# First MLP of a fused kernel in units of 512 tokens, with its transposes, norm statistics and weight splits rearranged

## The chip, the core and the metric

The kernel runs on one core of a Trainium2 chip. A core has five engines that run their own instruction streams and meet by semaphores: TensorE (PE; its weight loads are listed apart as PEld), VectorE (DVE), ScalarE (ACT), GpSimd (POOL) and SyncE (SP), which issues most DMAs here. The metric is the device time of one launch in microseconds. Sums below are made against the span of one profiled execution, from its first to its last instruction.

## What is computed

Three layers in one launch, all in float32 from inputs in HBM:

```python
# 1. linear attention with a complex decay, 4 batches x 8 heads, 768 steps, head size 48
scale = min(|a|, 0.999) / (|a| + 1e-6);  a = (a_re + i a_im) * scale
S = a[t] * S + outer(k[t], v[t]);  y[t] = q[t] @ real(S)
# 2. gated MLP, x: 3072 tokens x 384
xn = x / sqrt(mean(x * x) + 1e-6) * rms_g
x1 = (silu(xn @ w_gate) * (xn @ w_val)) @ w_out          # 384 -> 1536 -> 384
# 3. max MLP
out = max(x1 @ w1, x1 @ w2, x1 @ w3) @ w_out2            # 384 -> 768 -> 384
```

The matrix products of layers 2 and 3 are each made of three products in a reduced float format (fp32r in the profile): every operand is split in a high half, rounded, and a low half, the rest, and hi·hi, hi·lo and lo·hi are added up in PSUM.

## The kernel before

**Two blocks.** `attention_and_mlp1` runs layers 1 and 2 together, `mlp2` then runs layer 3. The change leaves the work of `mlp2` alone.

**Units, periods and slots.** Layers 1 and 2 go in 12 units of 256 tokens (`UT`), of two groups of 128 tokens each. Every engine's program is written as a walk over periods (one for each unit) of 26 slots (`SLOTS`), 13 for each group; `part(u, ...)` emits what each engine does in each slot, by hand. An engine executes in its program's order, so an instruction that waits holds back all behind it on that engine.

**Attention.** The 13 slots of a group: three transposes by TensorE (`LOAD_Q`, `LOAD_K`, `LOAD_R`, L842), each copied from PSUM by ACT (L484); seven levels, in slots 4 to 10, in which TensorE multiplies (L863, the last one L858) and DVE then scales q and k for the next level (L713) and copies masked scores (L718), so that each level needs the one before it; the output (L873 to L892, ACT copies L499 to L507) and the state (L897, L727 to L733). Beside it `polar(u+1, slot)` prepares the decays of the next unit in some thirty DVE and ACT operations (L437 to L472, L590 to L698); two products of TensorE belong to it (L824, L825), whose results DVE and ACT turn into phases.

**First MLP.** Unit u-1 is normalised in period u (ACT squares L519, DVE adds L738 and L740, a product with ones on TensorE L906, then DVE and ACT on 128x256 values L743 to L760), split into `x_hi` and `x_lo` (L513, L765), and its products start in slot 13 (`PREP`) of period u. Each of 12 parts f of the inner size takes two slots: nine products for the gate, nine for the value (L918), then nine for the output of part f-2 (L933), each 256 columns wide. Between them ACT and DVE make silu, the product with the value, and its two halves (L527, L771, L531, L775). Gate and value share one PSUM bank, of which there are two in turn (`pG[:, f % 2]`). Thus unit 0's MLP runs from the middle of period 1 to the middle of period 2, and after the last attention slot one and a half units of MLP are left.

**Weights.** The three weight matrices of the first MLP are cut in 36 chunks of 128x384. From slot 8 of period 0 to the middle of period 1 ACT copies each chunk to its high half (L564) and POOL subtracts (L424). ACT waits for all three matrices before the first chunk. In slots with no MLP yet, `keep_clock(6)` issues small products on TensorE without use (L942).

**PSUM.** Eight banks: `pL` two (scores, output), `pW` two (transposes, phases), `pG` two (gate and value), `pO` two (output of the MLP, mean).

Of the kernel before, what the change touches and what calls it, by code (L numbers as in the profile page):

```python
# [20 lines left out]
B, H, S, D = 4, 8, 768, 48  # L21
DM, FF, FF2 = 384, 1536, 768
D2 = 2 * D
P = 128
# [11 lines left out]
UT2 = 512  # L36
UNITS2 = TOK // UT2
# [3 lines left out]
ROUND = 1.5 * 2.0 ** 23  # L41
PI = math.pi
# [3 lines left out]
V_SIGN, V_POWER, V_FLIP, V_DEN0, V_PROD, V_RECIP2, V_RECIP1, V_RECIP0, V_REST, V_RECIP3, V_RMEPS, V_CORR, V_RDEN0 = range(1, 14)  # L46
V_MAG, V_DEN, V_ERR, V_RDEN, V_RATIO, V_QK, V_THETA, V_DECAY, V_FRAC0, V_FRAC1, V_QDECAY, V_DIAG = range(14, 26)
V_ALL = V_DIAG
G_QCOS0, G_QSIN0, G_KCOS0, G_KSIN0, G_QCOS1, G_QSIN1, G_KCOS1, G_KSIN1 = range(1, 9)
G_ALL = G_KSIN1  # L50
A_SQRE, A_SQIM, A_ABS, A_SQRT, A_SQROOT, A_LOSS, A_ATAN, A_TURN0, A_TURN1, A_SIN, A_ABSFRAC, A_COS = range(1, 13)
A_ALL = A_COS
# [7 lines left out]
PREP = 13  # L60
BAND = P // 2
# [74 lines left out]
def attention_and_mlp1(nc, psum, shared, q, k, v, a_re, a_im, wg, wv, wo, rms_g, w1, w2, w3,  # L136
# [5 lines left out]
    with ExitStack() as mem:  # L142
# [8 lines left out]
        pL, pW, pG, pO = psum[:, 0:2, :], psum[:, 2:4, :], psum[:, 4:6, :], psum[:, 6:8, :]  # L151
# [4 lines left out]
        def row(n, rows=1):  # L156
# [19 lines left out]
        QK = shared.X[:, 1, :, :].rearrange("p c t -> p (c t)")  # L176
# [4 lines left out]
        gain = sb("gain", [P, KC])  # L181
        right_angle = sb("right_angle", [P, 1])

        X, X1 = shared.X[:, 0, :, :], sb("X1", [P, KC, UT])
        x_hi, x_lo = sb("x_hi", [P, KC, UT], f32r), sb("x_lo", [P, KC, UT], f32r)
        SG, HR = sb("SG", [P, 2, UT]), sb("HR", [P, 2, UT])
        h_hi, h_lo = sb("h_hi", [P, 2, UT], f32r), sb("h_lo", [P, 2, UT], f32r)
        R0, R1, R2 = (X1[:, n, :] for n in range(3))
        mean = pO[:, 1, UT:2 * UT]
# [3 lines left out]
        weights_in, w2_in = s1("weights_in"), s1("w2_in")  # L193
        chunk_hi, chunk_lo = s1("chunk_hi"), s1("chunk_lo")
        cleared = s1("cleared")
# [9 lines left out]
        squares, summed, mean_ready, norm, root, xh_done, xl_done = (  # L205
            s1(n) for n in ("squares", "summed", "mean_ready", "norm", "root", "xh_done", "xl_done"))
        gv_ready, silu_done, h_raw, hh_done, hl_done, out_acc = (
            s1(n) for n in ("gv_ready", "silu_done", "h_raw", "hh_done", "hl_done", "out_acc"))
        x1_copied, x1_out = s1("x1_copied"), shared.x1_out
        newton = s1("newton")  # L210
# [9 lines left out]
        def split_chunks(period, slot):  # L220


            if not isinstance(period, int):
                return []
            if period in (0, 1):
                at, n_slots = period * SLOTS + slot - 8, SLOTS + PREP - 9
                if 0 <= at < n_slots:
                    return [(n, *chunks[n]) for n in range(at * len(chunks) // n_slots, (at + 1) * len(chunks) // n_slots)]
            if period == UNITS and PREP <= slot < PREP + NB2:
                return [(len(chunks) + slot - PREP, *chunks2[slot - PREP])]  # L230
            return []

# [24 lines left out]
        def mlp_step(engine, slot):  # L257

            m = slot - PREP
            f, second = divmod(m, 2)
            if engine == "pe":
                return [("value" if second else "gate", f)] * (0 <= f < NF) + \
                       [("out12" if second else "out0", f - 2)] * (2 <= f < NF + 2)
            if m == 2 * NF + 4:
                return [("end", None)]
            return [("combine", f - 1)] * (not second and 1 <= f <= NF) + \
                   [("split", f - 1)] * (second and 1 <= f <= NF)
# [889 lines left out]
```

## Time and profile before

| | us |
|---|---|
| median of 3 runs (1371.44 to 1376.84) | 1375.88 |
| the profiled execution, its own time | 1376.3 |
| its span, first to last instruction | 1374.5 |
| PE busy | 1273.3 (93%) |
| DVE busy | 901.9 (66%) |
| ACT busy | 595.1 (43%) |
| POOL busy | 161.3 (12%) |
| mean granted TensorE clock | 0.975 |

The profiled execution lies 0.4 us above the median, and 1.8 us of it lie outside its span. Products on TensorE are pipelined: the listed duration of one reaches over the start of the next, so what a product costs is the distance from its start to the next one's start. In rows of the timeline the columns are start in us, duration in us, engine, line and operation, and in brackets the idle time ahead of it with what ended it.

### The profile page before, as it was taken

The numbers are of one execution on the slowest core, as the hardware profiler recorded it, in microseconds if no ns is written. First come the engines' busy times: TensorE is split into PE (matmuls) and PEld (weight loads), VectorE is DVE, ScalarE is ACT, GpSimd is POOL, SyncE is SP. The second block draws the span as 40 slices with busy tenths as digits, with TensorE's granted clock in tenths as the row PEclk, the third lists the DMA queues.
The fourth block names the chain that finished last, engine by engine and source line by source line (L and its number), as shares of the span: only waits on it lengthen the run. The fifth ranks groups of instructions, "written<-read, shape, count | busy, mean of one in ns | idle before, by whom it ended". The sixth has DMA issues, their size and how long they took to land. (4 is left out here: it accounts for less than half of the span.)

```text
span 1374.5 us, 30960 instructions
## 1 busy us (share of the span) xinstructions
PE 1273.3 (93%) x13032; PEld 1158.1 (84%) x13032; DVE 901.9 (66%) x1318; ACT 595.1 (43%) x1082; POOL 161.3 (12%) x210
## 2 busy tenths in 40 slices
PE   0889899999999999999999999999999999999999
PEld 0778788888988888888888888889999788888888
DVE  6676977979697796979879796976544333223222
ACT  2445346465354645545565653544334222122122
POOL 0153411111011111001111110111000000000000
PEclk9989999999999999999999999999999999999999
DMA  4603012120211212011121203001310210111000
GB/s 87 222 21 75 6 26 54 33 62 19 50 33 37 53 38 57 19 43 36 41 53 42 53 19 69 15 13 31 110 39 27 70 46 11 37 46 36 12 23 23
DMA packets 158538, 61.37 MB, mean 45 GB/s; under 512 B 127424, under 2 KB 156480, under 8 KB 158400
## 3 DMA queue, kind: packets, MB, share of 16 engines
q1 hardware_dynamic: 154944, 54.67, 16.1%
q10 hardware_dynamic: 3456, 4.72, 0.9%
q8 instruction: 103, 1.69, 0.5%
q14 instruction: 35, 0.29, 0.1%
HBM read 45.22 MB, written 14.16 MB: 43 GB/s over the span
## 5 line engine op out<-in xcount | busy, mean ns | idle before, releaser
L863 PEld LDWEIGHTS psum<-QK_T 96*64 96x64 f32 x4608 | 153.1, 143 | 75.2 <-DVE QK_T L713 49.3
L863 PE MATMUL psum<-QK_T 96*64 96x32 f32 x4608 | 169.3, 228 | 41.4 <-DVE QK_T L713 41.3
L1113 PE MATMUL psum<-wg_hi,w_hi 128*128 128x512 f32 x648 | 201.0, 391 | 3.2 <-DVE wg_hi L1078 3.2
L1113 PEld LDWEIGHTS psum<-wg_hi,w_hi 128*128 128x128 f32 x648 | 122.3, 189 | 28.6 <-DVE wg_hi L1078 3.4
L1084 DVE TENSOR_TENSOR max<-max,psum 128x512 f32<-128x512 f32 x36 | 24.8, 688 | 176.2 <-ACT max L1047 176.2
L918 PE MATMUL psum<-x_hi,wg_hi 128*128 128x256 f32 x432 | 134.9, 312 | 0.3 <-DVE x_lo L765 0.2
L918 PE MATMUL psum<-x_hi,wv_hi 128*128 128x256 f32 x432 | 131.8, 305 | 0.0
L933 PE MATMUL psum<-h_hi,wo_hi 128*128 128x256 f32 x432 | 127.9, 296 | 1.7 <-DVE h_lo L775 1.4
L1113 PE MATMUL psum<-wg_hi,w_lo 128*128 128x512 f32 x324 | 126.6, 391 | 0.0
L933 PE MATMUL psum<-h_lo,wo_hi 128*128 128x256 f32 x432 | 124.6, 288 | 0.0
L933 PE MATMUL psum<-h_hi,wo_lo 128*128 128x256 f32 x432 | 123.8, 287 | 0.0
L918 PE MATMUL psum<-x_lo,wg_hi 128*128 128x256 f32 x432 | 123.6, 286 | 0.0
L918 PE MATMUL psum<-x_hi,wg_lo 128*128 128x256 f32 x432 | 123.6, 286 | 0.0
L918 PE MATMUL psum<-x_hi,wv_lo 128*128 128x256 f32 x432 | 123.4, 286 | 0.0
L918 PE MATMUL psum<-x_lo,wv_hi 128*128 128x256 f32 x432 | 122.6, 284 | 0.0
L713 DVE TENSOR_TENSOR QK_T<-QK_T,work 96x1024 f32<-96x1024 f32 x72 | 93.7, 1302 | 41.1 <-PE psum L863 41.1
L415 POOL TENSOR_TENSOR work<-RT 96x512 f32<-96x512 f32 x24 | 28.7, 1198 | 742.8 <-ACT RT L484 742.8
L527 ACT ACTIVATE SG<-psum 128x256 f32<-128x256 f32 x144 | 54.6, 379 | 136.4 <-PE psum L918 135.9
L713 DVE TENSOR_TENSOR QK_T<-QK_T,TOT 96x1024 f32<-96x1024 f32 (+1 forms) x72 | 84.4, 1172 | 39.7 <-PE psum L863 33.6
L775 DVE TENSOR_TENSOR h_lo<-HR,h_hi 128x256 fp32r<-128x256 f32 x144 | 71.4, 496 | 40.1 <-ACT h_hi L531 40.1
L771 DVE TENSOR_TENSOR HR<-SG,psum 128x256 f32<-128x256 f32 x144 | 58.6, 407 | 54.0 <-ACT SG L527 54.0
L842 PE MATMUL psum<-eye,work 128*96 128x128 f32 x576 | 75.0, 273 | 14.4 <-ACT QK_T L484 8.2
(143 smaller groups left out, 2914.0 us busy)
## 6 DMA issues: line engine op xcount, KB each, us to landing
work<-in_a_re SPq DMA_DIRECT2D x24, 192.0 KB, 3.1
work<-in_a_im SPq DMA_DIRECT2D x24, 192.0 KB, 3.6
work<-in_q SPq DMA_DIRECT2D x24, 192.0 KB, 4.0
work<-in_k SPq DMA_DIRECT2D x24, 192.0 KB, 3.9
work<-in_v SPq DMA_DIRECT2D x24, 192.0 KB, 4.0
y_dram<-Y SPq DMA_DIRECT2D x48, 96.0 KB, 2.1
X<-y_dram SPq DMA_DIRECT2D x12, 384.0 KB, 3.5
x_dram<-X SPq DMA_DIRECT2D x12, 384.0 KB, 2.5
```

What stands on the lines that cost most here:

```text
L415: tt(TOT[l + 1].rearrange("p h n -> p (h n)"), tot[:, :, 0], tot[:, :, 1], ALU.mult).then_inc(totals, 1)
L527: nc.scalar.activation(SG[:, f % 2, :], pG[:, f % 2, 0:UT], ACT.Silu).then_inc(silu_done, 1)
L713: tt(qk, qk, totals_of_other_half(l, sides_needed(g, l)), ALU.mult).then_inc(scaled, 1)
L771: tt(HR[:, f % 2, :], SG[:, f % 2, :], pG[:, f % 2, UT:2 * UT], ALU.mult).then_inc(h_raw, 1)
L775: tt(h_lo[:, f % 2, :], HR[:, f % 2, :], h_hi[:, f % 2, :].bitcast(f32), ALU.subtract).then_inc(hl_done, 1)
L842: last_ = nc.tensor.transpose(pW[0:D2, h // 4, (h % 4) * P:(h % 4 + 1) * P], src, eye[:])
L863: m = mm(pL[cols, l % 2, h * HALF:(h + 1) * HALF].rearrange("p (n x) -> p n x", x=x), KT[:, h, cols], QT[:, h, cols].rearrange("p (n two x ...
L918: m = mm(pG[:, f % 2, o:o + UT], w[:, c, cols], x[:, c, :], start=(n == 0), stop=(n == 3 * KC - 1))
L933: m = mm(o, w[:, f, cols], x[:, f % 2, :], start=(f == 0 and n == 0 and c != 1), stop=(f == NF - 1 and n == 2), skip_group_check=True)
L1084: tt(M[:, j % 2, :], M[:, j % 2, :], pH[:, 3 * (j % 2) + 1, :], ALU.max).then_inc(max_done, 1)
L1113: m = mm(pH[:, 3 * (j % 2) + b, :], w, x[:, c, :], start=(n == 0), stop=(n == 3 * KC - 1))
```

## The change

- The first MLP runs in 6 units of 512 tokens (`WIDE`), each over a cycle of 52 slots, from slot 13 of period 2i+2. Its products are 512 columns wide, 27 for each part f in the order gate f, value f, output f-1, and are dealt out to slots by a table (`SHARES`). Gate and value have one bank each (`pG`, `pV`), not in turn. The output takes three banks.
- The transposes go in halves of four heads over three banks (`pL` two, `pW` one), each half with its own copy by ACT. `pW` is one bank now and also takes the phases, the mean, the scale and the state product.
- The norm: DVE's two adds are gone. TensorE multiplies the squares (stationary) with one column of ones, so that the mean comes out as 128x2 values with tokens in rows; root, reciprocal and Newton step work on these 128x2 values; ACT spreads the result over a diagonal (two 128x128 operations) and one product with ones brings it to 128x256.
- Weights' low halves: TensorE forms raw - hi in PSUM (`eye` x raw in float32, minus `eye` x hi in fp32r) and ACT copies it out; POOL's subtractions are gone. One chunk a slot in slots 4 to 11 and 17 to 24 of periods 0 and 1 and 4 to 7 of period 2. The matrices are loaded before the second unit's inputs and have a semaphore each. `keep_clock(4)` stands in slots of periods 0 and 1 without a chunk.
- DVE and ACT steps of `polar` and of the rotation change order and slot; `DIAG` moves from slot 24 to 20. DVE's wait for the constants moves behind the first `polar`. The gain comes as a contiguous array.

The core of the diff:

```diff
-        pL, pW, pG, pO = psum[:, 0:2, :], psum[:, 2:4, :], psum[:, 4:6, :], psum[:, 6:8, :]
+        pL, pW, pG, pV, pO = psum[:, 0:2, :], psum[:, 2, :], psum[:, 3, :], psum[:, 4, :], psum[:, 5:8, :]
...
+WT = 2 * UT
+WIDE = TOK // WT
+CYCLE = 2 * 26
+GROUP = 3 * KC
+KEEP = 4
+SPLITS, at = {}, 0
+for period, slot, count in [(u, n, 1) for u in (0, 1) for n in (*range(4, 12), *range(17, 25))] + [(2, n, 1) for n in range(4, 8)]:
+    SPLITS[period, slot] = (at, count)
+    at += count
+SHARES = (5, 6, 6, 8, 8, 9, 4, 5, 7, 4, 3, 5, 6)
...
+        order = [("gate", 0), ("value", 0)] + [(kind, f) for f in range(1, NF) for kind, f in (("gate", f), ("value", f), ("out", f - 1))] + [("out", NF - 1)]
+        products = [(kind, f, n) for kind, f in order for n in range(GROUP)]
...
+        def wide_unit(u, slot):
+            return divmod(u * SLOTS + slot - 2 * SLOTS - PREP, CYCLE)
...
             def load_x(u):
                 wait_nop(sp, y_out, 32 * TPU * (u + 1))
-                wait_nop(sp, norm, NV * u)
-                wait_nop(sp, xl_done, u)
-                sp.dma_start(X[:], y_dram[:, bass.ds(u * UT, UT)].rearrange("(c p) t -> p c t", p=P)).then_inc(x_in, 16)
+                wait_nop(sp, xl_done, KC * (u // 2))
+                wait_nop(sp, x1_out, 32 * (u // 2 - 1))
+                sp.dma_start(X[:, u % 2, :, :], y_dram[:, bass.ds(u * UT, UT)].rearrange("(c p) t -> p c t", p=P)).then_inc(x_in, 16)
...
             load_v(0, 0, 0)
+            for n, (raw, w) in enumerate(((shared.wg_raw, wg), (shared.wv_raw, wv), (shared.wo_raw, wo))):
+                sp.dma_start(raw[:], w.rearrange("(c p) n -> p c n", p=P)).then_inc(weights_in[n], 16)
             load_a(0, 1, 1)
             load_qk(0, 1, 1)
-            for raw, w in ((shared.wg_raw, wg), (shared.wv_raw, wv), (shared.wo_raw, wo)):
-                sp.dma_start(raw[:], w.rearrange("(c p) n -> p c n", p=P)).then_inc(weights_in, 16)
...
-                    for n, raw, hi, lo in split_chunks(u, slot):
-                        if n < len(chunks):
-                            pool.wait_ge(chunk_hi, n + 1)
-                            tt(lo, raw, hi.bitcast(f32), ALU.subtract).then_inc(chunk_lo, 1)
...
+                    for half in range(2):
+                        n = 2 * stage_no + half
+                        act.wait_ge(tr_ready, n_tr(g) + n + 1)
+                        nc.scalar.activation(dst[:, half * H // 2:(half + 1) * H // 2, :].rearrange("p h t -> p (h t)"),
+                                             bank(n)[0:D2, :], ACT.Copy).then_inc(tr_copied, 1)
...
+            def weights(period, slot):
+                for n in split_chunks(period, slot):
+                    raw, hi, lo = chunks[n]
+                    if n % 12 == 0:
+                        act.wait_ge(weights_in[n // 12], 16)
+                    nc.scalar.activation(hi, raw, ACT.Copy).then_inc(chunk_hi, 1)
+                    for m in [n - 1] * (n > 0) + [n] * (n == len(chunks) - 1):
+                        act.wait_ge(chunk_diff, m + 1)
+                        nc.scalar.activation(chunks[m][2], chunk_psum(m), ACT.Copy).then_inc(chunk_lo, 1)
...
-                    tt(X1[:, 0, :], X1[:, 0, :], X1[:, 1, :], ALU.add).then_inc(summed, 1)
-                    dve.wait_ge(summed, 2 * u + 1)
-                    tt(X1[:, 0, :], X1[:, 0, :], X1[:, 2, :], ALU.add).then_inc(summed, 1)
...
+                if slot == 5 and 1 <= u <= UNITS:
+                    pe.wait_ge(squares, u)
+                    pe.wait_ge(tr_copied, n_tr(min(TPU * u, TPU * UNITS - 1)) + 6)
+                    for t in range(TPU):
+                        for c in range(KC):
+                            m = mm(mean[:, t:t + 1], X1[:, c, t * P:(t + 1) * P], ones[:, 0:1], start=(c == 0), stop=(c == KC - 1))
+                    m.then_inc(mean_ready, 1)
+                if slot == 9 and 1 <= u <= UNITS:
+                    pe.wait_ge(spread_done, TPU * u)
+                    mm(scale, ones[:], spread, start=True, stop=True).then_inc(scale_ready, 1)
...
+                        o, hi, lo = (pG, wg_hi, wg_lo) if kind == "gate" else (pV, wv_hi, wv_lo)
+                        if n == 0:
+                            wait(pe, silu_done if kind == "gate" else h_raw, NF * i + f)
...
+            def weights(period, slot):
+                for n in split_chunks(period, slot):
+                    raw, hi, lo = chunks[n]
+                    if n == 0:
+                        pe.wait_ge(minus_done, 1)
+                    pe.wait_ge(chunk_hi, n + 1)
+                    wait(pe, chunk_lo, n - 2)
+                    mm(chunk_psum(n), eye[:], raw, start=True, stop=False)
+                    mm(chunk_psum(n), minus_eye[:], hi, start=False, stop=True).then_inc(chunk_diff, 1)
```

## Rows read from the trace of the kernel before

**Rows 1.** Stretches: length, busy of PE, PEld, DVE, ACT, POOL, then PEclk, DMA share, GB/s.

```profile
0.00:42.90 42.90, 7.88 (x24) 4.78 (x24) 23.75 (x28) 14.30 (x16) 1.83 (x6) 1.00 0.37 73
42.90:81.20 38.30, 34.62 (x444) 32.83 (x445) 24.64 (x32) 15.23 (x27) 12.26 (x13) 0.96 0.62 212
81.20:128.40 47.20, 41.23 (x470) 37.37 (x469) 37.89 (x37) 21.20 (x39) 22.42 (x22) 0.89 0.11 22
128.40:173.50 45.10, 37.65 (x464) 35.10 (x463) 35.81 (x39) 20.61 (x39) 20.55 (x22) 0.92 0.19 41
173.50:1005.70 832.20, 791.38 (x9731) 729.27 (x9731) 661.81 (x995) 428.19 (x786) 104.26 (x147) 0.97 0.18 41
1005.70:1072.20 66.50, 61.53 (x503) 60.45 (x502) 30.49 (x61) 28.81 (x60) 0.00 (x0) 1.00 0.13 40
1072.20:1374.50 302.30, 299.06 (x1404) 258.28 (x1404) 87.47 (x131) 66.74 (x118) 0.00 (x0) 0.99 0.10 33
```

**Rows 2.** The chain that ended last: one unit's products in the second MLP.

```profile
1123.64 36.76 PE psum L1113 x162
```

**Rows 3.** Timeline of PE: products of 256 columns behind a level; then 27 on.

```profile
990.26 0.39 PE L918 MATMUL psum<-x_hi,wv_hi 128*128 128x256 f32 x1
990.48 0.28 PE L918 MATMUL psum<-x_lo,wv_hi 128*128 128x256 f32 x1
...
1008.39 0.28 PE L918 MATMUL psum<-x_hi,wg_hi 128*128 128x256 f32 x1
...
1011.63 0.29 PE L918 MATMUL psum<-x_hi,wg_hi 128*128 128x256 f32 x1
```

**Rows 4.** Timeline of period 0: levels at full pace, then ACT's wait for the weights.

```profile
55.52 1.12 PE L863 MATMUL psum<-QK_T 96*64 96x32 f32 x32
56.58 1.60 PE L942 MATMUL psum<-tri,ones 128*128 128x128 f32 x12
58.11 1.12 PE L863 MATMUL psum<-QK_T 96*64 96x32 f32 x32
...
71.66 1.35 ACT L564 ACTIVATE wg_hi<-wg_raw 128x384 fp32r<-128x384 f32 x3 [15.34 <-DMA wo_raw<-in_moe_w_out]
```

**Rows 5.** DMA issues: the last weight matrix, KB, us from issue to landing.

```profile
wo_raw<-in_moe_w_out SPq DMA_DIRECT2D x1, 2304.0 KB, 20.7
```

**Rows 6.** Timeline, second half of period 0: L713 beside POOL's subtractions, and alone.

```profile
91.15 5.10 DVE L713 TENSOR_TENSOR QK_T<-QK_T,RT 96x1024 f32<-96x1024 f32 x1
...
103.00 1.22 DVE L713 TENSOR_TENSOR QK_T<-QK_T,work 96x1024 f32<-96x1024 f32 x1 [1.50 <-PE psum L863]
```

**Rows 7.** Groups from 128.4 to 173.5 us: busy, mean ns of one, idle before.

```profile
L713 DVE TENSOR_TENSOR QK_T<-QK_T,work 96x1024 f32<-96x1024 f32 x3 | 8.4, 2811 | 0.4 <-PE psum L863 0.4
```

**Rows 8.** Timeline of PE: a level at the lower clock, two float32 products at the higher.

```profile
101.02 1.92 PE L863 MATMUL psum<-QK_T 96*64 96x32 f32 x32
...
106.52 0.81 PE L825 MATMUL psum<-work,last 128*128 128x384 f32 x2
```

**Rows 9.** Timeline of the preamble: DVE's start, first products, ACT's start on unit 1.

```profile
9.91 0.96 DVE L590 SCALAR_TENSOR_TENSOR work<-work 128x768 int32<-128x768 int32 x1 [8.51 <-DMA gain<-in_moe_rms_g]
...
30.26 1.62 PE L824 MATMUL psum<-work,tri 128*128 128x384 f32 x2 [30.26 <-DVE work L650]
...
46.65 0.84 ACT L437 ACTIVATE work<-work 128x768 f32<-128x768 f32 x1 [0.84 <-DVE work L698]
```

**Rows 10.** Waits of PE from 213 to 967 us: total, times, longest.

```profile
PE psum L863 <- DVE QK_T L713: 27.1, 28, 1.5
```

**Rows 11.** Groups by line and form of the whole run, columns as in rows 7.

```profile
L775 DVE TENSOR_TENSOR h_lo<-HR,h_hi 128x256 fp32r<-128x256 f32 x144 | 71.4, 496 | 40.1 <-ACT h_hi L531 40.1
L771 DVE TENSOR_TENSOR HR<-SG,psum 128x256 f32<-128x256 f32 x144 | 58.6, 407 | 54.0 <-ACT SG L527 54.0
L1088 DVE TENSOR_TENSOR wv_hi<-max,wg_lo 128x512 fp32r<-128x512 f32 x36 | 24.9, 693 | 25.2 <-ACT wg_lo L1051 25.2
L746 DVE RECIPROCAL X<-X 128x256 f32<-128x256 f32 x12 | 20.9, 1742 | 0.0
```

More of the change, by code:

```diff
@@ L220, in split_chunks, with split_chunks2 @@
         def split_chunks(period, slot):
[L223 to L228, printed above, removed]
+            first, count = SPLITS.get((period, slot), (0, 0))
+            return list(range(first, first + count))
+        def split_chunks2(period, slot):
             if period == UNITS and PREP <= slot < PREP + NB2:
@@ L254, in sides_needed @@
             return (0, 1)
[L257 to L269, printed above, removed]
@@ new lines, in attention_and_mlp1, with slot_of @@
+        products = [(kind, f, n) for kind, f in order for n in range(GROUP)]
+        last_product = {(kind, f): GROUP * at + GROUP - 1 for at, (kind, f) in enumerate(order)}
+        shares = [SHARES[(slot + PREP) % 13] for slot in range(CYCLE)]
+        ends = [sum(shares[:slot + 1]) for slot in range(CYCLE)]
+        slot_of_product = [next(slot for slot, end in enumerate(ends) if at * ends[-1] < end * len(products)) for at in range(len(products))]
+        def slot_of(product):
+            return slot_of_product[product]
@@ new lines, in wide_unit, with mlp_steps @@
+        def wide_unit(u, slot):
+            return divmod(u * SLOTS + slot - 2 * SLOTS - PREP, CYCLE)
+        def mlp_steps(u, slot):
+            i, m = wide_unit(u, slot)
+            steps = []
+            for n, at in ((i, m), (i - 1, m + CYCLE)):
+                if 0 <= n < WIDE:
+                    for f in range(NF):
+                        steps += [("silu", n, f)] * (slot_of(last_product["gate", f]) + AFTER_GATE == at)
+                        steps += [("mult", n, f)] * (slot_of(last_product["value", f]) + AFTER_VALUE == at)
+                        steps += [("split", n, f)] * (slot_of(last_product["value", f]) + AFTER_MULT == at)
+                    steps += [("end", n, at - CYCLE - 1)] * (CYCLE < at <= CYCLE + KC)
+            return steps
@@ L282, in first_of_batch @@
+        def periods(part):
+            for u in range(UNITS + 3):
+                part(u, attention=u < UNITS, polar=u < UNITS - 1, norm=1 <= u <= UNITS)
         def first_of_batch(g):
@@ L560, in part @@
+                    weights(u, slot)
+                    for n, raw, hi, lo in split_chunks2(u, slot):
                         if n == len(chunks):
```

508 lines of the change are left out of this document (254 added, 254 removed).

## Prediction

> **What bounds the kernel now.** I read the busy time by stretches first, then the waits of PE, then the timeline where a wait stood. The stretches [rows 1] cut the run in four parts.
>
> - The preamble, to 42.9 us: PE is nearly empty, DVE and ACT make the first unit's decays.
> - A lead without MLP, 42.9 to 173.5 us: three half periods of 38.3, 47.2 and 45.1 us. PE is listed busy, but much of that is `keep_clock`; the chain is attention's own.
> - The covered part, 173.5 to 1005.7 us: attention and MLP together in 10.5 periods, 832.2 / 10.5 = 79.26 us each. PE is busy 95% here and DVE 80%: TensorE's work is the bound, with small holes.
> - The rest: 66.5 us for one and a half units of MLP, then 302.3 us of second MLP, in which the chain that ended last lies on PE almost alone [rows 2].
>
> So a change pays if it takes TensorE time, or its holes, out of the covered part, and costs if it leaves TensorE uncovered for longer. This change does both.
>
> **512 columns instead of 256.** At the higher clock 27 products of 256 columns, a whole part f, go from 1008.39 to 1011.63 us, 0.120 us each, with nothing between them [rows 3]. In the second MLP 162 products of 512 columns take 36.76 us, 0.2269 each [rows 2]. The first MLP has 12 x 324 = 3888 products of 256 or 1944 of 512: 466.6 against 441.1 us, 25.5 us saved, 2.12 us for each unit of 256 tokens, which then costs 36.76 us of PE. The first product behind a level costs 0.22 instead of 0.12 us (990.26 to 990.48) whatever its width [rows 3], so these seams neither gain nor lose.
>
> **The MLP starts one period later.** Unit 0 of 512 tokens needs both of its halves and starts in slot 13 of period 2, where unit 0 of 256 started in slot 13 of period 1. The lead grows from three half periods to five, the covered part shrinks from 10.5 to 9.5 periods, and 2.5 instead of 1.5 units of 256 stand uncovered behind attention. No work is added by that, but PE waits on the level chain in two more half periods.
>
> How long is a half period without MLP? The three of now carry things that the change removes:
>
> - First, 38.3 us: ACT waited 15.3 us for the last weight matrix and then rounded three chunks in 1.35 us ahead of the copy that the output needs [rows 4]; with the hand-overs behind it I take 1.8 us off, which gives 36.5. The loads move ahead of the second unit's inputs and are issued near 13 us; with 20.7 us to landing [rows 5] they are there by 34, before slot 4.
> - Second, 47.2 us: DVE's operations with two inputs from SBUF are stretched beside POOL's subtractions, L713 from 1.22 to 5.10 us at worst [rows 6]. Over this half's operations I add up 10.8 us beyond the same lines' usual lengths, 7.6 of them on the seven L713; 36.4 remains.
> - Third, 45.1 us: 6.9 us of such excess, most of it on three L713 at 2.81 us in the mean [rows 7], and 2 us for the norm on DVE; 36.2 remains.
>
> The Trainium skill says why (SBUF — State Buffer, "SBUF: two separate sides"): DVE and GpSimd share one port pair, locked for a whole instruction. Reckoned by that lock alone, 36 subtractions of some 1.04 us could give back up to 37 us; the traced excess is 17.7, and it is what my sum uses.
>
> The new work in these slots: a chunk costs PE a float32 and an fp32r product of 384 columns, about 0.65 + 0.18 = 0.83 us, after the pair L825 of the same width, listed at 0.81 us with its end reaching over the next start [rows 8], and the width's share of 0.227; ACT has a copy in, 0.45 each in the three of 1.35 us [rows 4], and one out, about 0.5. Both lie beside DVE: a level repeats every 2.59 us [rows 4], set by DVE's L713, L718 and one step of `polar`, while PE needs 1.2 + 0.83 and a seam. I cost them at nothing in the slots; without that cover, 36 x 0.83 = 30 us would be the bill. ACT and PE now wait for each other in every such slot, so that allowance is small rather than none.
>
> Sum of the lead: the preamble 42.9 - 1.7 (DVE no longer waits at 9.91 for the constants, and could begin at some 8.2, when ACT's squares are there [rows 9]) + 0.5 for one rotation step ahead of q = 41.7; plus 36.5 + 36.4 + 36.2 + 36.4 + 36.2 = 181.7, the last two taken as repeats; 223.4, rounded to **224 us** against 173.5. That is 50.5 us later, for one period of 79.3 us less in the covered part.
>
> **The covered period.** From 79.26 comes off the 2.12. The holes: from 213 to 967 us PE waited 27.1 us for L713 [rows 10], 2.9 us in each of 9.5 periods, and with the small waits on transposes some 3.9. And the clock: its mean is 0.97 [rows 1], 0.03 x 79 = 2.4 us a period. So 6.3 us stand open. DVE, which makes most holes, loses per period 6 x (2 x 0.496 + 2 x 0.407 - 0.693 - 0.687) = 2.5 us by larger tiles, and some 4 us by the norm on 128x2 values (the reciprocal alone is 1.74, the two adds and four Newton steps the rest) [rows 11]: a tenth of its 66 us. ACT gains by larger tiles about what it loses by half copies. PE gets 0.4 us more of norm (six one-column products and one of 256 float32 columns for two such of now). On the other side gate and value lose their second bank: gate f+1 waits for silu f, with value f and output f-1 between, 4 us of PE; value f+1 likewise. A DVE or ACT queue later than 4 us shows there. Between a gain of 5.9 and a loss of 1.5 us a period I take a gain of 1.5, nearer to the low end, since the level chain itself is unchanged. New period: 79.26 - 2.12 - 1.5 = 75.64; 9.5 of them 718.6 us.
>
> **Behind attention.** 66.5 + 36.76 for one more unit, - 1.5 x 2.12 for the better rate of the others, + 0.6 for a third copy at the end = 100.7 us. The old 66.5 us exceed the 58.3 of one and a half units' products by 8 us, which hold the last unit's norm and the hand-over to the second MLP; I keep them, though the norm now has two hand-overs more and the same 13 slots to fit in. The second MLP keeps 302.3.
>
> **Sum.** 224 + 718.6 + 100.7 + 302.3 = 1345.6 us of span; with 1.8 outside it 1347.4, forecast **1348 us**, against 1376.3 of the profiled execution (0.4 above the median of 1375.88). As differences: +50.5 lead, -113.6 covered part, +34.2 behind.
>
> **Rivals.**
>
> 1. *The lead runs at the lower clock* (14%). Now `keep_clock(6)` fills each level slot with 1.6 us of products [rows 4], and even so the mean clock of the second half was 0.89 [rows 1]. The change leaves 0.83 us of chunk products there, or `keep_clock(4)`, and nothing from slot 8 of period 2. At the lower clock L863 takes 1.92 instead of 1.12 us [rows 8], and a float32 pair 1.62 [rows 9], so a chunk some 1.75: with seams 4.0 us a slot against 2.6: TensorE then sets the pace. Thirty level slots x 1.35 = 40 us: **1388, slower**. It decides from about 26 us on, if two thirds of the level slots are slow. For it: 0.89. Against: in the half period before it, without the long L713 of 5.10 us that left PE empty [rows 6], the mean was 0.96 [rows 1]. The Trainium skill (TensorE: Matmul & The Clock Gate, "What's actually happening") has the half rate as the default and activity as what releases it; by that rule the thinner lead is the likelier to stay slow, which is why this rival has its chance.
> 2. *Single banks and shared `pW` turn into waits* (13%). Gate waits for silu behind ACT's eight diagonal copies and table loads, the scale product on PE for ACT. The period loses 1.5 instead of gaining 1.5: 9.5 x 3 = 28.5, 1347.4 + 28.5, **1376, no change**. Against: 4 us of slack.
> 3. *The holes close* (17%). The hand order fits; the gain of 1.5 becomes 3.6, 9.5 x 2.1 = 20 us more: **1328**.
> 4. *The 512 columns bring only half of their 25.5 us among the small products, or the early weight loads hold up the second unit's inputs* (6%): about **1360**. The inputs are issued when the first phases are asked for, near 30 us, and first used at 46.65 [rows 9]; the weights should have landed by 34.
> 5. The forecast itself 50%, with 1334 to 1364 by its unknown terms.
>
> **How the numbers follow.** The likeliest time is 1348. For 8 in 10 the range must reach the closed holes below and the no-change case above: **1320 to 1386**. Left out are most of rival 1 and the tails. Half a per cent, 6.9 us, is about what a measurement of this kernel can tell from no change. Below 1369 lie the forecast, rivals 3 and 4, and little else: faster 0.72. Rival 2 and part of 1 lie within 0.5%: 0.12. The rest of 1, with a bad rival 2, is slower: 0.16.
>
> **What would show each step.** Products of 512 columns 0.227 us apart in the first MLP. The first of them at 224 us; if at 250 or later with a mean clock under 0.85 in the lead, rival 1. L713 at 1.22 us throughout the lead. Between corresponding output copies (L507) in the covered part 75.6 us; if PE waits for silu or for the product with the value appear, rival 2. From the last output copy to the second MLP 101 us; a wait of PE for the norm of the last unit over 4 us would be a term that I left out. The forecast is wrong if the two added half periods take much over 36 us each, since nothing else in the sum is as large and as untested: each us there counts twice, and each us in the covered period 9.5 times.

## The result, and the profile after

| | before | after |
|---|---|---|
| median, us (13 executions each, one chip) | 1374.82 | 1364.03 |
| lowest and highest | 1370.21, 1377.42 | 1353.44, 1371.16 |
| time after / time before | | 0.9927, 95% interval [0.9909, 0.9946] |
| span of the profiled execution | 1374.5 | 1362.2 |

Faster by 0.73%, where 2.0% was forecast. The page of the changed kernel, its busy line and the clock in 40 slices of 34 us:

```profile
PE 1284.9 (94%) x11032; PEld 1039.4 (76%) x11032; DVE 822.9 (60%) x1156; ACT 576.8 (42%) x1072; POOL 98.8 (7%) x174
PEclk9896895999999999999999999999999999999999
```

VectorE has lost 79 us and GpSimd 62 us against the table of before. The dips of the clock, 6 and 5, lie in slices 4 and 7, in the lead. Cut into stretches at the copies of the output, the first one from 36.00 us, where no copy lies (columns as in [rows 1]; the granted clock is the first number behind POOL's):

```profile
36.00:71.00 35.00, 28.05 (x339) 22.82 (x338) 25.43 (x34) 22.94 (x45) 4.27 (x7) 0.90 0.15 29
71.00:109.30 38.30, 33.72 (x376) 26.33 (x376) 26.34 (x34) 22.22 (x46) 4.91 (x7) 0.90 0.13 27
109.30:156.00 46.70, 42.99 (x382) 34.54 (x382) 26.50 (x39) 21.05 (x46) 4.18 (x7) 0.68 0.18 39
156.00:191.40 35.40, 30.76 (x376) 23.97 (x376) 26.03 (x34) 22.06 (x45) 4.91 (x7) 1.00 0.14 29
191.40:237.00 45.60, 38.01 (x346) 30.52 (x347) 28.26 (x40) 18.88 (x41) 4.39 (x7) 0.60 0.19 40
237.00:955.70 718.70, 707.92 (x7380) 561.53 (x7380) 547.36 (x770) 357.50 (x670) 74.29 (x133) 0.99 0.18 43
955.70:1059.70 104.00, 97.89 (x423) 77.85 (x421) 33.53 (x53) 35.00 (x57) 0.00 (x0) 1.00 0.10 32
1059.70:1362.20 302.50, 299.22 (x1404) 258.44 (x1404) 87.40 (x131) 66.68 (x118) 0.00 (x0) 0.99 0.10 34
```

From 36.00 us to the fifth copy 201.0 us pass, and the two long stretches have a clock of 0.68 and 0.60. The first product of the first MLP starts at 240.38 us. Behind 50 us the clock was at its lower level in three stretches of the lead, with full speed between them:

```profile
101.30:118.40 17.10, 15.99 (x100) 13.67 (x99) 5.25 (x11) 4.91 (x10) 0.00 (x0) 0.50 0.28 65
118.40:128.60 10.20, 8.29 (x111) 7.16 (x110) 4.45 (x6) 10.17 (x22) 4.18 (x7) 1.00 0.33 67
128.60:149.10 20.50, 20.12 (x158) 14.82 (x158) 12.96 (x20) 6.61 (x16) 0.00 (x0) 0.50 0.00 1
149.10:200.30 51.20, 42.40 (x501) 33.53 (x501) 36.61 (x49) 29.68 (x58) 4.91 (x7) 1.00 0.23 49
200.30:241.30 41.00, 36.30 (x320) 29.31 (x319) 26.57 (x38) 16.17 (x37) 4.39 (x7) 0.50 0.07 15
```

The time goes with the clock from one execution to the next too: of the 13, the fastest (1353.44 us) has a mean clock of 0.977 and the slowest (1371.16) one of 0.958.

The half periods of the forecast run from first transpose to first transpose, as the cuts of [rows 1] do. In the changed kernel these transposes (L896) start at 41.36, 74.47, 115.53, 159.44 and 194.81 us. Cut like this, and with the rest set against the forecast:

| part | forecast | measured |
|---|---|---|
| preamble, to the first transpose | 41.7 | 41.4 |
| half period 1 | 36.5 | 33.1 |
| half period 2 | 36.4 | 41.1 |
| half period 3 | 36.2 | 43.9 |
| half period 4 | 36.4 | 35.4 |
| half period 5, to the first MLP's products | 36.2 | 45.6 |
| these six together | 223.4, rounded to 224 | 240.4 |
| covered part | 718.6 (9.5 x 75.64) | 715.3 (9.5 x 75.3) |
| behind attention | 100.7 | 104.0 |
| second MLP | 302.3 | 302.5 |
| span | 1345.6 | 1362.2 |

Of the miss of 16.6 us 16.4 are the lead's; the covered part and the part behind attention cancel. Level slots with a chunk in the timeline of PE, in half period 3, first before the clock fell at 128.6 us and then behind it:

```profile
126.03 0.91 PE L1010 MATMUL psum<-wv_raw,eye 128*128 128x384 f32 x2 [1.01 <-ACT wv_hi L618]
127.05 1.12 PE L916 MATMUL psum<-QK_T 96*64 96x32 f32 x32
...
136.97 1.92 PE L916 MATMUL psum<-QK_T 96*64 96x32 f32 x32
138.83 1.65 PE L1010 MATMUL psum<-wv_raw,eye 128*128 128x384 f32 x2
139.70 1.09 PE L1011 MATMUL psum<-wv_hi,minus_eye 128*128 128x384 f32 x1
140.73 1.92 PE L916 MATMUL psum<-QK_T 96*64 96x32 f32 x32
```

From level to level (L916) 3.76 us pass, and nothing stands between the three operations: at the lower of the two levels of the clock (1.2 GHz) TensorE is itself the bound of the slot. At the higher level (2.4 GHz) the same products are listed at 1.12, 0.91 and 0.63 us, and from level to level 2.45 to 3.8 us pass.

VectorE did what was forecast in the lead. Its scaling L769 (L713 of before, [rows 6, 7]), one tile's view, durations as least/median/greatest in ns:

```profile
L769 DVE TENSOR_TENSOR QK_T<-QK_T,work x15: 1207/1222/1248, 53.9 to 218.4; 96x1024 f32<-96x1024 f32 x15
```

In the covered part PE waits for little (us in total, times, longest), against 27.1 us for L713 in [rows 10]:

```profile
PE psum L916 <- DVE QK_T L769: 4.7, 8, 0.6
PE psum L981 <- DVE h_lo L828: 4.5, 4, 1.3
```

Last, the spacing of 512-column products, with nothing between them: in the first MLP behind attention a whole part f of 27 products, and in the second MLP a step of three:

```profile
1014.86 0.40 PE L993 MATMUL psum<-x_hi,wg_hi 128*128 128x512 f32 x1
...
1021.16 0.40 PE L993 MATMUL psum<-x_hi,wg_hi 128*128 128x512 f32 x1
...
1069.61 0.61 PE L1180 MATMUL psum<-wg_hi,w_hi 128*128 128x512 f32 x2
...
1070.29 0.61 PE L1180 MATMUL psum<-wg_hi,w_hi 128*128 128x512 f32 x2
```

6.30 / 27 = 0.2333 us in the first MLP, 0.68 / 3 = 0.2267 in the second, where [rows 2] gave 0.2269. The forecast had taken that figure for the first MLP: 1944 x 0.0064 = 12.4 us too good.

### The profile page after: what moved, and what is told of

It is laid out like the page before. It is cut to its first block and busy times, and to the rows that moved or that the text cites. A ratio compares the mean times of both kernels' runs of the same rounds, so it can differ in the third digit from the quotient of the medians.

```text
span 1362.2 us, 26506 instructions
## 1 busy us (share of the span) xinstructions
PE 1284.9 (94%) x11032; PEld 1039.4 (76%) x11032; DVE 822.9 (60%) x1156; ACT 576.8 (42%) x1072; POOL 98.8 (7%) x174
## 5 line engine op out<-in xcount | busy, mean ns | idle before, releaser
L916 PEld LDWEIGHTS psum<-QK_T 96*64 96x64 f32 x4608 | 154.4, 144 | 68.6 <-DVE QK_T L769 36.3
L1180 PE MATMUL psum<-wg_hi,w_hi 128*128 128x512 f32 x648 | 201.0, 392 | 4.4 <-DVE wg_hi L1145 4.4
L916 PE MATMUL psum<-QK_T 96*64 96x32 f32 x4608 | 170.6, 229 | 8.6 <-DVE QK_T L769 8.6
L769 DVE TENSOR_TENSOR QK_T<-QK_T,work 96x1024 f32<-96x1024 f32 x72 | 87.8, 1220 | 31.1 <-PE psum L916 30.6
L981 PE MATMUL psum<-h_hi,wo_hi 128*128 128x512 f32 x216 | 91.1, 422 | 5.6 <-DVE h_lo L828 5.5
L769 DVE TENSOR_TENSOR QK_T<-QK_T,TOT 96x1024 f32<-96x1024 f32 (+1 forms) x72 | 82.4, 1144 | 22.8 <-PE psum L911 15.2
L993 PE MATMUL psum<-x_hi,wv_hi 128*128 128x512 f32 x216 | 90.3, 418 | 0.6 <-DVE SG L824 0.6
L993 PE MATMUL psum<-x_hi,wg_hi 128*128 128x512 f32 x216 | 90.1, 417 | 0.0
L981 PE MATMUL psum<-h_lo,wo_hi 128*128 128x512 f32 x216 | 88.5, 410 | 0.0
L993 PE MATMUL psum<-x_hi,wv_lo 128*128 128x512 f32 x216 | 88.1, 408 | 0.0
L896 PE MATMUL psum<-eye,work 128*96 128x128 f32 x576 | 80.2, 282 | 7.8 <-DVE work L733 3.6
L993 PE MATMUL psum<-x_lo,wv_hi 128*128 128x512 f32 x216 | 87.4, 404 | 0.0
L993 PE MATMUL psum<-x_hi,wg_lo 128*128 128x512 f32 x216 | 87.3, 404 | 0.0
L981 PE MATMUL psum<-h_hi,wo_lo 128*128 128x512 f32 x216 | 87.1, 403 | 0.0
L824 DVE TENSOR_TENSOR SG<-SG,psum 128x512 f32<-128x512 f32 x72 | 49.0, 680 | 62.8 <-PE psum L993 62.0
L993 PE MATMUL psum<-x_lo,wg_hi 128*128 128x512 f32 x216 | 85.3, 395 | 0.0
```

The lines of the kernel that those rows point to most:

```text
L769: tt(qk, qk, totals_of_other_half(l, sides_needed(g, l)), ALU.mult).then_inc(scaled, 1)
L824: tt(SG[:, f % 2, :], SG[:, f % 2, :], pV[:], ALU.mult).then_inc(h_raw, 1)
L896: last_ = nc.tensor.transpose(bank(n)[0:D2, (h % 4) * P:(h % 4 + 1) * P], src, eye[:])
L916: m = mm(pL[cols, l % 2, h * HALF:(h + 1) * HALF].rearrange("p (n x) -> p n x", x=x), KT[:, h, cols], QT[:, h, cols].rearrange("p (n two x ...
L981: m = mm(pO[:, c, :], w[:, f, cols], x[:, f % 2, :], start=(f == 0 and n == 0), stop=(f == NF - 1 and n == 2))
L993: m = mm(o[:], w[:, c, cols], x[:, c, :], start=(n == 0), stop=(n == GROUP - 1))
```

## Experiments

### The lead and its clock

**e1_keep** fills the lead's level slots more: two filling products beside a chunk, four elsewhere, and also in the first half of period 2.

```diff
+                    if split_chunks(u, slot):
+                        keep_clock(2)
                     weights(u, slot)
-                    if u < 2 and not split_chunks(u, slot):
-                        keep_clock(KEEP)
+                    if (u < 2 or (u == 2 and slot < PREP)) and not split_chunks(u, slot):
+                        keep_clock(4 if u < 2 else 4)
```

> The changed kernel, with keep_clock(2) ahead of the chunk products in every lead slot that has a chunk, and keep_clock(4) in every other lead slot, the last nine of period 2's first half included, so that TensorE's empty time in the lead is filled. Clock theory (the lead overran its 224 us by 16 because TensorE fell to 1.2 GHz in it): the mean granted clock of the lead rises from about 0.8 to over 0.95, level slots repeat every 2.9 us instead of 3.76, the first 512-column product of the MLP starts near 226 us instead of 240.4, and the time is 10 to 15 us under the changed kernel's 1364, about 1350, with less scatter. Rival, hand-overs (ACT and TensorE wait for each other once a chunk, whatever the clock): the start stays near 240 or moves later by the added products, and the time is 1364 or more.

Measured: **1344.47 us** (1342.23 to 1345.61), ratio to before 0.9785 [0.9764, 0.9806]. The stretches of the lead and the covered part:

```profile
36.00:71.80 35.80, 32.11 (x371) 27.13 (x369) 25.87 (x34) 22.92 (x45) 4.27 (x7) 0.90 0.14 29
71.80:107.80 36.00, 34.45 (x408) 27.84 (x408) 25.88 (x34) 22.08 (x45) 4.92 (x7) 1.00 0.14 29
107.80:144.80 37.00, 33.95 (x414) 28.06 (x414) 25.96 (x38) 20.94 (x46) 4.20 (x7) 1.00 0.23 49
144.80:180.80 36.00, 34.43 (x408) 27.83 (x408) 26.10 (x35) 22.08 (x45) 4.92 (x7) 1.00 0.14 29
180.80:217.30 36.50, 33.09 (x420) 28.34 (x421) 25.79 (x38) 18.80 (x41) 4.19 (x7) 1.00 0.23 50
217.30:935.60 718.30, 707.57 (x7394) 561.43 (x7394) 548.81 (x773) 357.52 (x670) 74.51 (x133) 0.99 0.18 43
```

From 36.00 us to the fifth copy of the output 181.3 us pass instead of 201.0; 19.7 less, and the time fell by 19.6, more than the 10 to 15 expected. The covered part didn't move. More work on TensorE, less time: what the lead had taken beyond the sum was the clock's. TensorE's waits for ACT's rounded chunks fell too, from 13.2 to 4.7 us in the lead, since the filling stands ahead of the chunk products; but a wait that is filled with useless products saves no time by itself.

**e3_no_keep** is the other direction: `KEEP = 0`, no filling in the lead's slots.

> The changed kernel with keep_clock taken out of all lead slots (the eight products ahead of period 0 go too only where they hang on the same number; they stay here). Clock theory: more of the lead is at 1.2 GHz, its mean clock falls below 0.75, the MLP starts 5 to 25 us later than 240 us, the time is 1370 to 1388. Hand-over theory: the products without use only stood in the way, so the start is the same or up to 3 us earlier, 1361 to 1364.

Measured: 1379.63 us (1369.70 to 1382.33), ratio 1.0033 [1.0014, 1.0053]. The first and third stretch of its lead:

```profile
36.00:82.00 46.00, 39.10 (x308) 29.05 (x308) 27.89 (x35) 23.73 (x46) 4.39 (x7) 0.55 0.10 21
...
123.40:167.20 43.80, 36.51 (x343) 27.66 (x342) 27.81 (x39) 21.16 (x45) 4.19 (x7) 0.69 0.19 42
```

With no filling the changed kernel lies 0.33% above the kernel before, where it lay 0.73% below. The Trainium skill (TensorE: Matmul & The Clock Gate, "What's actually happening") has the half rate as the default and activity as what releases it; the three kernels agree: five stretches at 0.55 to 0.82 here, two of five low in the changed kernel, none in e1_keep, whose first stretch has 0.90 and the others 1.00.

**e4_pool** undoes one part: POOL subtracts the low halves again, no chunk products on TensorE, and six filling products in every slot of the lead.

```diff
+                    for n in split_chunks(u, slot):
+                        raw, hi, lo = chunks[n]
+                        pool.wait_ge(chunk_hi, n + 1)
+                        tt(lo, raw, hi.bitcast(f32), ALU.subtract).then_inc(chunk_lo, 1)
...
-                    weights(u, slot)
-                    if u < 2 and not split_chunks(u, slot):
-                        keep_clock(KEEP)
+                    if u < 2 or (u == 2 and slot < PREP):
+                        keep_clock(6)
```

> The changed kernel with one part undone: the low halves of the weights are subtracted by POOL again, the chunk products and ACT's copies out of PSUM are gone, and keep_clock(6) stands in every slot of the lead as in the kernel before. If POOL's subtractions stretch DVE's operations with two inputs from SBUF, L769's mean in the lead rises from 1.22 to 1.7 to 2.2 us, some 18 us are added over the 36 chunks, and what the clock gives back (up to 15 us) about cancels it: start of the MLP at 235 to 250 us, 1357 to 1372. If the stretching in the kernel before had another cause (the weights' DMAs, which land earlier now), L769 stays at 1.22 and the start is near 226, 1350.

Measured: 1380.41 us (1375.76 to 1382.09), ratio 1.0043 [1.0027, 1.0060]. Two stretches of its lead, and a group of VectorE in it:

```profile
79.50:127.00 47.50, 43.87 (x470) 39.02 (x470) 31.42 (x34) 18.77 (x37) 16.80 (x15) 0.82 0.11 22
127.00:169.80 42.80, 38.18 (x476) 35.76 (x476) 30.14 (x39) 17.70 (x38) 15.45 (x15) 0.92 0.20 43
```

```profile
L704 DVE SCALAR_TENSOR_TENSOR work<-work 128x768 f32<-128x768 f32 x2 | 8.4, 4182 | 0.0
```

That is slower than either expectation. One operation of VectorE takes 4.18 us beside POOL, where the same form takes 0.96 in e1_keep. The Trainium skill (SBUF — State Buffer, "SBUF: two separate sides") has a port pair that VectorE and GpSimd share; the trace agrees. The scaling L770 (L769 of the changed kernel) had been expected at 1.7 to 2.2 us in the mean; it takes 1.52 in its most stretched form, so other operations of VectorE bear most of it. The first product of the MLP moves from 220.5 us (e1_keep) to 256.5, but the six filling products have a price of their own: with 4 and 6 of them and the low halves still on TensorE (e12b_keep46, below) it stands at 237.5. That run's base has it at 218.8, so the filling costs some 19 us, and 17 to 19 of the 36 are left for the low halves on POOL, part of them by the lower clock in these stretches. The prediction had counted 17.7.

**b1_keep10**: the kernel before with ten filling products a slot instead of six, to see if it too only lacked the clock.

> The kernel before with 10 filling products per lead slot instead of 6. Theory A (the lead before was also held up by the clock, 0.89 to 0.96 in three of its stretches, and by nothing else): the stretches come down to about 42 us and the time to about 1362 us, so that at full clock the change is worth some 18 us rather than 30. Theory B (the lead before was bound by VectorE stretched by GpSimd, 5.10 us against 1.22 for one scaling): the clock rises to over 0.97 and the time stays within 5 us of 1373.

Measured: 1389.35 us (1381.81 to 1390.80), ratio 1.0103 [1.0043, 1.0163]. Its second and third half period:

```profile
82.90:135.10 52.20, 49.53 (x573) 46.26 (x574) 34.76 (x35) 21.84 (x41) 21.00 (x23) 0.97 0.10 20
135.10:186.90 51.80, 48.72 (x567) 46.60 (x567) 35.08 (x39) 19.96 (x38) 19.86 (x22) 0.93 0.17 36
```

The clock of the second rose from 0.89 to 0.97 and it took 52.2 us instead of 47.2: neither theory had it. From level to level in period 0, at full clock, 3.48 us pass instead of 2.59 [rows 4]: ten products reach beyond the slot's length, and the filling becomes the bound.

**e12_keep13** and **e12b_keep46** find the dose in the changed kernel. Their base is e9k_place (below; 1336.77 us with 2 beside a chunk and 4 elsewhere).

> e9k_place (1336.8 us: 2 filling products in the lead's slots with a chunk, 4 in the others) with one filling product less in each: 1 and 3. Theory A (the level slots are held by VectorE once the clock is up, so the filling costs nothing): if 1 and 3 suffice, the halves of the lead stay at 36 to 37 us and the time within 2 us of 1336.8; if they don't, one or more halves go to 45 us as in the changed kernel, 1345 to 1365 us. Theory B (the filling holds TensorE up): 60 slots x 0.1 to 0.2 us less, 1325 to 1331 us.

> e9k_place with two filling products more in each slot of the lead: 4 and 6. Theory A (filling costs nothing below the slot's length under VectorE): within 3 us of 1336.8. Theory B (TensorE sets the pace of the lead at 34.4 busy of 36.0 us): 130 slots x 2 x 0.22 us of additional products, of which the holes take some, 15 to 50 us more, 1352 to 1385 us.

Measured: one less, 1347.16 us, the middle of four executions at 1338.30, 1338.97, 1355.34 and 1362.81 with mean clocks of 0.986, 0.987, 0.969 and 0.965, ratio 0.9805 [0.9718, 0.9891]; two more, 1353.83 (1352.80 to 1354.86), at 0.992 to 0.994, ratio 0.9856 [0.9824, 0.9887]. The base has 0.9725 [0.9661, 0.9790]. The second and last stretch of the lead with 1 and 3, then the second with 4 and 6:

```profile
70.00:105.00 35.00, 31.95 (x382) 24.86 (x382) 26.13 (x34) 22.13 (x45) 4.84 (x7) 1.00 0.14 30
...
176.50:218.00 41.50, 36.66 (x393) 31.04 (x394) 27.66 (x40) 19.03 (x41) 4.42 (x7) 0.82 0.21 44
```

```profile
76.60:116.40 39.80, 39.72 (x463) 33.51 (x461) 25.42 (x33) 22.24 (x45) 5.19 (x7) 1.00 0.13 26
```

With less, a half period at full clock is 1 us shorter (35.0 against 36.0), but in this execution the last of them fell to 0.82 and took 41.5; how often it falls seems to differ from one execution to the next, since the four times follow the four clocks. With more, TensorE is busy 39.7 of 39.8 us. More filling loses clear of noise. Less filling isn't told from the base by its interval: two executions lie within 3 us of it, two 19 and 26 us above. So 2 and 4 are near the best, and what less filling risks is a drop of the clock.

### What closed the holes of the covered part

**e13_norm_cost**, on e1_keep: VectorE gets back work of the size that the norm in token rows took from it, on operands nobody reads.

```diff
+                for k in {2: (0, 1), 5: (2,), 6: (3, 4, 5, 6)}.get(slot, ()):
+                    dve.wait_ge(filler, 7 * u + k + 1)
+                    if k == 2:
+                        nc.vector.reciprocal(F1[:], F0[:]).then_inc(filler, 1)
+                    else:
+                        tt(F1[:], F0[:], F0[:], ALU.mult).then_inc(filler, 1)
```

> e1_keep with VectorE given back what the statistics in token rows took from it: in each period one reciprocal of 128x256 (1.74 us) and six products of 128x256 (0.40 us each) on operands nobody reads, 4.2 us in all. Theory A (VectorE's relief is what closed TensorE's waits for the scaled halves): those waits come back, 1 to 2 us for each of 9.5 periods, 1355 to 1363 us. Theory B (the waits went because the MLP's products, 512 wide, cover them): within 4 us of 1344.5.

Measured: **1392.72 us** (1389.50 to 1395.16), 48 more than e1_keep. The stretch of the covered part, and PE's wait for the scaling from 217 to 930 us, 4.7 us in e1_keep:

```profile
228.00:985.50 757.50, 729.31 (x7395) 578.01 (x7394) 586.15 (x834) 357.71 (x670) 74.72 (x133) 0.96 0.17 41
```

```profile
PE psum L925 <- DVE QK_T L771: 20.7, 12, 2.3
```

The products took 0.50 us rather than 0.40, so 4.8 us a period were added. The covered part grew by 39.2 us, 4.1 a period: nearly all that VectorE got. PE idles 28.2 us of it instead of 10.7 (17.5 more), and is *busy* 21.7 us more with the same products, at a clock of 0.96 instead of 0.99. A hole is paid twice: as idle time, and in the lower clock that goes with it. Theory A had the mechanism, and 10 to 19 us where 48 were measured. The rest of the 48 us lies in the lead, where the added work stands too: the first product of the MLP starts at 231.3 us instead of 220.5. Four of the seven operations stand in slot 6, in the kernel before in slot 10, so this is work of the same size and not the old norm itself.

**e7k_two_banks**, on e1_keep: a half of the transposes waits for the copy one step earlier, so that two banks are in flight, not three.

```diff
-                        if n > 2:
-                            pe.wait_ge(tr_copied, n_tr(g) + n - 2)
+                        if n > 1:
+                            pe.wait_ge(tr_copied, n_tr(g) + n - 1)
```

> Base: e1_keep (1344.5 us). The transposes in halves wait for the copy one step earlier, so that only two of the three banks are in flight. Theory A (the third bank is what closed the waits between transposes and copies): TensorE's waits for the QK_T copies come back, some 0.1 to 0.2 us for each of 4 halves of a group in 24 groups, 10 to 20 us more, 1355 to 1365 us. Theory B (VectorE's relief, from the statistics in token rows, closed the holes): within 3 us of 1344.5, and the wait of the level products for the scaling stays under 9 us.

Measured: 1347.74 us (1346.16 to 1349.62), 3.3 more. The wait that comes back, 0.4 us in e1_keep:

```profile
PE psum L896 <- ACT QK_T L520: 5.3, 8, 0.9
```

Neither theory's number, but near B. The stretch of the covered part grows from 718.3 to 722.3 us, so the third bank is worth some 3 to 4 us, though beside this run the kernel before was 2.8 us slower than beside e1_keep, so the times alone don't tell 3 us from nothing.

### The width, and where its operand lies

**e5k_256**, on e1_keep: each product of 512 columns as two of 256 (the output's products likewise).

```diff
-                        m = mm(o[:], w[:, c, cols], x[:, c, :], start=(n == 0), stop=(n == GROUP - 1))
+                        for q in (0, UT):
+                            m = mm(o[:, q:q + UT], w[:, c, cols], x[:, c, q:q + UT], start=(n == 0 and q == 0), stop=(n == GROUP - 1), skip_group_check=True)
```

> Base: e1_keep (1344.5 us), so that the lead's clock does not blur the reading. Each 512-column product of the first MLP is issued as two products of 256 columns into the two halves of the same bank. Theory A (the width is worth what the spacings of the profiles say, 0.2333 us against 2 x 0.120): 1944 x 0.0067 = 13 us more, 1357 us, and a period between Y copies of 77 us instead of 75.6. Theory B (the width was worth what was forecast, 1944 x 0.0131 = 25.5 us): 1370 us. Theory C (TensorE has slack there, the width is worth nothing): under 1348 us.

Measured: 1351.86 us (1351.76 to 1354.33), 7.4 more. Fifteen pairs:

```profile
985.19 0.40 PE L995 MATMUL psum<-x_hi,wv_hi 128*128 128x256 f32 x2
...
988.79 0.40 PE L995 MATMUL psum<-x_hi,wg_hi 128*128 128x256 f32 x2
```

0.240 us a pair. Spacing alone would make 13 us. Behind attention it is there (106.4 us against 103.9 in e1_keep, where 405 x 0.0067 = 2.7 were due); the covered part grows by 6.4 us where 1539 x 0.0067 = 10.3 were due. TensorE's idle time in it hardly changes (9.9 against 10.7 us), so the holes don't take up the rest, and where it goes stays open. The 512 columns were worth 7 us of the 25.5 forecast.

**e2_pad**, **e9k_place**, **e10_pad928** ask why 0.2333 and not 0.2267. e2_pad shifts the moving operands of the first MLP by 32 bytes (base: the changed kernel). e9k_place, on e1_keep, allocates them ahead of `QK_T`; e10_pad928, on e1_keep too, leaves them where they are behind 928 free bytes.

```diff
         X, X1 = shared.X, sb("X1", [P, KC, UT])
+        sb("pad", [P, 232])
         x_hi, x_lo = sb("x_hi", [P, KC, WT], f32r), sb("x_lo", [P, KC, WT], f32r)
```

> The changed kernel with 32 bytes of padding ahead of X1, x_hi, x_lo, SG, h_hi and h_lo, nothing else. In the changed kernel products of 512 columns follow each other every 0.2333 us in the first MLP and every 0.2269 in the second. Address theory (the moving operands of the first MLP start 32 bytes off a 64-byte boundary, those of the second do not): the spacing in the first MLP becomes 0.227, 1944 x 0.0064 = 12 us less, about 1352. Rival (the spacing comes from something else, the order of the weights or the banks written): spacing 0.2333 and 1364 as before. The other way round, if the padding moves them off a boundary: spacing above 0.2333 and over 1364.

> Base: e1_keep (1344.5 us). The moving operands of the first MLP (x_hi, x_lo, h_hi, h_lo) are allocated ahead of QK_T instead of behind the constants: another place in SBUF, same computation. Theory A (where the moving operand lies is why a 512-column product takes 0.2333 us in the first MLP and 0.2269 in the second): spacing 0.227, 1944 x 0.0064 = 12 us less, 1332 us. Theory B (it is something else): spacing 0.233 and 1343 to 1346 us.

> e1_keep with 928 bytes left free ahead of x_hi, so that its address has the same remainder by 2048 as in e9k_place, but it stays behind the constants. Theory A (the remainder of the address decides): spacing 0.227 us and about 1337 us. Theory B (the region, or the distance to the weights, decides): spacing 0.233 and 1343 to 1346 us.

Measured: e2_pad 1362.19 us (1358.67 to 1371.83), not to be told from the changed kernel, spacing 0.2325. e9k_place **1336.77 us** (1332.51 to 1337.81), ratio to before 0.9725 [0.9661, 0.9790], and e10_pad928 **1336.55 us** (1335.32 to 1337.60), ratio 0.9733 [0.9707, 0.9758]. The 27 products of e10_pad928:

```profile
1000.92 0.39 PE L994 MATMUL psum<-x_hi,wg_hi 128*128 128x512 f32 x1
...
1007.04 0.39 PE L994 MATMUL psum<-x_hi,wg_hi 128*128 128x512 f32 x1
```

6.12 / 27 = 0.2267. So it is the operand's address, not its region: as allocated, `x_hi`, `x_lo`, `h_hi` and `h_lo` start at a remainder of 1248 by 2048 bytes in the changed kernel, 1280 in e2_pad and 128 in the two fast ones. 8 us of the 12.4 come back; within the covered part, where attention's instructions stand between the products, the spacing of neighbours less than 0.3 us apart falls only from 0.2334 to 0.2304 (means over 300 to 500 us). Which step in the address does it was not tried, and why the covered part gains only half stays open.

**e11_256_place** and **b2_place** have products of 256 columns in the place of e9k_place: the first is e5k_256 there, the second the kernel before.

> e9k_place (moving operands of the first MLP in the other place, 1336.8 us) with each 512-column product split into two of 256. Theory A (a product costs a fixed amount over its columns, and the place adds to it for each product): the pair takes under 0.240 us, some 0.233, and the time is 8 to 12 us over e9k_place, 1345 to 1349 us. Theory B (in the better place the width is worth nothing): within 3 us of 1336.8. Theory C (the width is worth more there, the pair stays at 0.240): 1944 x 0.0133 = 26 us at most, about 1352 to 1362 us.

> The kernel before with its x_hi, x_lo, h_hi, h_lo allocated ahead of QK_T, as in e9k_place. Theory A (the place costs TensorE for products of any width): the spacing of the 256-column products falls from 0.120 to some 0.117 or less, and 3888 x 0.003 = 12 us at most go, 1362 to 1370 us. Theory B (it matters at 512 columns only): 0.120 and within 3 us of before.

Measured: e11_256_place 1353.16 us (1351.97 to 1354.46), 16.4 over e9k_place and no better than e5k_256. b2_place 1373.18 us, ratio 0.9984 [0.9957, 1.0010]. In neither is the spacing of 256-column products other than 0.120: at 256 columns these addresses make no difference. Only at 512 does it cost, and so it hid half of what the width is worth: 7.4 us in the place chosen, 16.4 in the better one.

## Why the prediction missed

**Right.** The preamble (41.7 us forecast, 41.4 measured), VectorE without stretching in the lead (1.22 us), the second MLP, and the lead at full clock: in e1_keep the five half periods take 179.2 us from the first transpose (41.31 us) to the first product of the MLP (220.51), where 181.7 were forecast. That kernel's 1344.5 us lie 3.5 from the forecast. The covered period came out as forecast too, 75.64 us against 75.6 between corresponding output copies (18 groups from 274.35 to 954.95 us: 680.60 / 9), but by luck, as two of its terms show below.

**The step that failed** is the lead: "I cost them at nothing in the slots", together with half periods of 36.4 and 36.2 us, "the last two taken as repeats". Both hold at 2.4 GHz only. At 1.2 GHz a slot is TensorE's own, 3.76 us (4.0 forecast in rival 1; 2.6 forecast and 2.45 to 3.8 measured at the higher level). Behind 50 us the clock was low for 78.6 us in all, up to the lead's end, and the half periods that it touched, 2, 3 and 5, took 41.1, 43.9 and 45.6 us. The five together were 17.3 us over the sum of 181.7, with the first 3.4 under; 0.3 of it came back in the preamble and 0.6 in the rounding to 224. That is rival 1, given 14%, in a smaller form: I had priced it as all or nothing (40 us) and not as a state that some stretches fall into. The row for it was there: 0.89 with *six* filling products in every slot [rows 1], to be thinned to four, and to none beside a chunk.

The slot was misread in part as well. The prediction has its 2.59 us set by VectorE. In [rows 4] TensorE is without a gap in it (1.06 us from the level to the filling, 1.53 from there to the next level), and 6 us on, in a slot of the same 2.59 us, VectorE waits:

```profile
61.88 1.22 DVE L713 TENSOR_TENSOR QK_T<-QK_T,work 96x1024 f32<-96x1024 f32 x1 [1.03 <-PE psum L863]
```

**The rate term was mis-sized**: 2.12 us a period from 0.2269 us a product; with the measured 0.2333 it is 162 x (0.240 - 0.2333) = 1.09. With every 512-column product split in two, the whole time grows by 7.4 us, not 25.5. A spacing was carried from one place of the kernel to another with the same shape and another address. So the first half of rival 4 (6%), that the columns bring only half of their 25.5 us, came true.

**The term of the holes was mis-sized the other way**: 1.5 us a period taken, "nearer to the low end", and 79.26 - 75.62 - 1.09 = 2.55 left over. TensorE's idle time shows the same: (832.20 - 791.38) / 10.5 = 3.9 us a period before [rows 1], (718.70 - 707.92) / 9.5 = 1.1 after. e13_norm_cost says what such a relief is worth: 4.8 us of VectorE a period cost 4.1, and the change had taken 5.4 a period from it (661.81 / 10.5 to 547.36 / 9.5). The prediction had weighed VectorE's relief as "a tenth of its 66 us" and held the gain low "since the level chain itself is unchanged"; but in that chain TensorE waits for VectorE again and again, whatever VectorE's mean load is. How much of the 2.55 us is the norm's and how much the larger tiles' or the transposes' was not taken apart. This is rival 3's half-way point. The two errors cancelled in the period, and the right 75.64 is no proof of its terms.

**Behind attention**: 104.0 for 100.7; some 405 products x 0.0064 = 2.6 us of the 3.3 is the same rate.

**Rivals 2 and 4**: no wait of PE for silu appears, and one of 0.6 us for the product with the value, behind attention, so the single banks cost next to nothing that the waits show. What is new are the 4.5 us for `h_lo` in the covered part: the output products now follow one part behind (f-1), and two parts behind (f-2) before, where no such wait stood from 213 to 967 us. The early weight loads, moved alone, were not tried.

## What to carry to other kernels

When a change thins out TensorE's work in a phase, price that phase at both levels of the clock, stretch by stretch, and measure the dose of filling products from both sides: here 2 beside a chunk and 4 elsewhere gave 1336.8 us, one less of each 1338 to 1363 with the clock, and two more cost 17 us. An engine that feeds TensorE within a chain has no slack in its mean busy share; give it work on purpose and see what it costs. Before a product's spacing is taken over from another part of a kernel, compare the operands' addresses too.

The best version run is e10_pad928 (filling of e1_keep, and 928 bytes): 1336.55 us, 2.7% under the kernel before.

## What was not expected of the hardware

- The spacing of fp32r products of 512 columns depends on where the moving operand lies in SBUF: 0.2333 against 0.2267 us. At 256 columns it doesn't: 0.120 in both places tried.
- 17.5 us more of idle time in a stretch of 757 went with a mean clock of 0.96 instead of 0.99, and with 21.7 us more of busy time for the same products.
- Adding 4 products a slot to the kernel before raised its clock and its time (0.89 to 0.97; 47.2 to 52.2 us in one half period).
